# The opening of a chain of a delta-rule recurrence and two MLPs: its order, the first load of x, and matmuls of a blank tile

### What is the reference?

```python
def _attn_ref(q, k, v, beta) -> np.ndarray:      # (4, 8, 768, 48)
    B, H, S, D = q.shape
    k_n = k / (np.linalg.norm(k, axis=-1, keepdims=True) + 1e-06)
    state = np.zeros((B, H, D, D), dtype=np.float32)
    y = np.zeros_like(q)
    for t in range(S):
        kt, vt, bt = (k_n[:, :, t], v[:, :, t], beta[:, :, t, None])
        y[:, :, t] = np.einsum('bhd,bhde->bhe', q[:, :, t], state)
        v_old = np.einsum('bhde,bhd->bhe', state, kt)
        state = state + bt[:, :, :, None] * np.einsum('bhd,bhe->bhde', kt, vt - v_old)
    return y.astype(np.float32)

x = attn_out.transpose(0, 2, 1, 3).reshape(B * S, H * D)     # 3072 x 384
h = np.maximum(x @ w_in, 0.0)                                # d_ff 2048
x = (h * h) @ w_out
h = np.maximum(np.maximum(x @ w1, x @ w2), x @ w3)           # d_ff 768
out = h @ w_out2
```

### What was edited?

- The plan of the opening has another order: the second and third key products stand earlier, ScalarE's and VectorE's work for the roots and the norms of round 1 has places of its own, and the mask of the first query scores is applied after the first inverse.
- The points of round 1 begin at step 17 of tile 0 and end at step 29 (16 and 31 before).
- The first y is stored and read back as x in two halves, the high part by the queue of SyncE and the low part by that of ScalarE. Later x come in six pieces instead of two, each with a semaphore per 128 rows.
- A tile of zeros, `blank`, is multiplied by itself on TensorE into an otherwise unused bank: 8 times at the start, 11 before X of round 0, 3 before each T, V, R and Y until the first H, and 12 before that H.
- GpSimd's scaling of the first values waits for four steps of the inverse.
- In the second MLP each of a tile's four result banks is signalled alone, and their copies are shared by ScalarE (even) and VectorE (odd).

The diff, cut to its core (left out: declarations of semaphores and of `blank`, waits renamed to match, and the split of the result signal `yo_set` into two):

```diff
--- before.py
+++ after.py
...
@@ -155,14 +158,14 @@
         def chain(r):
             more = r + 1 < NR
-            out = [("X", r), ("T", r)]
             if r:
+                out = [("X", r), ("T", r)]
                 out += [("K", 2 * r + 2), ("K", 2 * r + 3), ("root", r + 1)] if more else []
                 for s in (2 * r, 2 * r + 1):
                     out += [("Q", s), ("R", s), ("V", s), ("Y", s), ("S", s)]
                 return out
-            return out + [("lo", 0), ("V", 0), ("K", 2), ("lo", 1), ("Y", 0), ("S", 0), ("Q", 1), ("R", 1), ("lo", 2),
-                          ("K", 3), ("root", 1), ("V", 1), ("Y", 1), ("S", 1)]
+            return [("X", 0), ("T", 0), ("mask", 0), ("K", 2), ("V", 0), ("K", 3), ("lo", 0), ("Y", 0), ("S", 0), ("lo", 1), ("Q", 1),
+                    ("R", 1), ("lo", 2), ("V", 1), ("root", 1), ("Y", 1), ("norm", 1), ("S", 1)]
         def feed(t):
             out = []
@@ -186,14 +189,14 @@
                     at += 1
             return out + work[at:]
-        plan = [("K", 0), ("K", 1), ("root", 0), ("Q", 0)] + chain(0) + [("x", 0)]
+        plan = [("K", 0), ("K", 1), ("root", 0), ("norm", 0), ("Q", 0)] + chain(0) + [("x", 0)]
         for t in range(NR):
             steps = feed(t)
             if t == 0:
-                for i, n in ((3, 3), (9, 4), (15, 5), (21, 6)):
+                for i, n in ((1, 3), (9, 4), (16, 5), (23, 6)):
                     steps.insert(i, ("lo", n))
             if t + 1 < NR:
-                begin, end = (16, 31) if t == 0 else (2, 27)
+                begin, end = (17, 29) if t == 0 else (2, 27)
                 steps = merged(steps, chain(t + 1), begin, end) + [("x", t + 1)]
             if t + 1 == NR:
                 for n in range(NW2):
@@ -205,11 +208,12 @@
         BANKS, BEFORE = {}, {}
-        ring = [w for w in plan if w[0] in ON_PE and w not in (("K", 2), ("K", 3))]
+        ring = [w for w in plan if w[0] in ON_PE and w not in (("Q", 0), ("K", 2), ("K", 3))]
         for i, w in enumerate(ring):
             BANKS[w] = (att[2 * i % 3], att[(2 * i + 1) % 3])
             BEFORE[w] = (ring[i - 2] if i >= 2 else None, ring[i - 1] if i >= 1 else None)
         BANKS["K", 2] = BANKS["K", 3] = (acc[0], acc[1])
+        BANKS["Q", 0] = (hid[0], hid[1])
 
...
@@ -255,11 +260,11 @@
                     if what == "V" and i % 2 == 0:
                         flush(i // 2, ("ttt", 2))
                         pe = max(pe, ve)
-                    pe += us[what] * (2 if i < 2 and what not in "HP" else 1)
+                    pe += 2.5 if w == ("X", 0) else us[what] * (2 if i < 2 and what not in "HP" else 1)
                 if what == "root":
                     flush(i, ("gather", 2))
-                    todo += [("norm", i, 0, 3.2)] + inverse_work(i)
-                    free["norm", i, 0] = max(pe, ve) + 1.0
+                    todo += [("norm", i, 0, 3.2)] * (i > 1) + inverse_work(i)
+                    free["norm" if i > 1 else "inv", i, 0] = max(pe, ve) + 1.0
                 elif what == "K" and i % 2 == 1:
                     todo += [("gather", i // 2, b, 1.9) for b in range(3)]
                     free["gather", i // 2, 0] = pe + 1.6
...
@@ -328,21 +333,26 @@
             def y_store(s):
                 at = s // 2 * TT_ + s % 2 * NG * P
                 for g in range(NG):
-                    for src, dst, done in ((y_hi, yh_v, yh_set), (y_lo, yl_v, yl_set)):
+                    for src, dst, done in ((y_hi, yh_v, yh_set), (y_lo, yl_v, yl_set))[:1 if s < 2 else 2]:
                         sp.wait_ge(done, 2 * s + g + 1)
                         for e in range(2):
                             rows = slice(CK * e, CK * e + D)
                             sp.dma_start(dst[(e + g) % 2][:, :, at + P * g:at + P * g + P],
                                          src[rows, g].bitcast(F32).rearrange("d (n b) t -> d n (b t)", b=NB)
-                                         ).then_inc(st_y, 16)
+                                         ).then_inc(st_y if s > 1 else st_y0[0], 16)
+
+            def x_first(j):
+                sp.wait_ge(st_y0[0], N_ST // 2 * (j + 1))
+                cols = slice(NG * P * j, NG * P * j + NG * P)
+                sp.dma_start(x_hi[:, :, cols].bitcast(F32), xh_v[:, :, cols]).then_inc(ld_x0, 16)
             def x_load(t):
-                sp.wait_ge(st_y, N_ST * 2 * (t + 1))
-                if t:
-                    sp.wait_ge(h_p, NF * t)
+                sp.wait_ge(st_y, N_ST * 2 * t)
+                sp.wait_ge(h_p, NF * t)
                 cols = slice(t * TT_, t * TT_ + TT_)
-                sp.dma_start(x_hi[:, :, :].bitcast(F32), xh_v[:, :, cols]).then_inc(ld_x, 16)
-                sp.dma_start(x_lo[:, :, :].bitcast(F32), xl_v[:, :, cols]).then_inc(ld_x, 16)
+                for k in range(KM):
+                    sp.dma_start(x_hi[:, k, :].bitcast(F32), xh_v[:, k, cols]).then_inc(ld_x[k], 16)
+                    sp.dma_start(x_lo[:, k, :].bitcast(F32), xl_v[:, k, cols]).then_inc(ld_x[k], 16)
             def x2_store(t):
                 sp.wait_ge(xo_set, t * KM + KM)
@@ -356,9 +366,9 @@
                 sp.dma_start(z_raw[t % 2][:, :, :], x2_v[:, :, t * TT_:t * TT_ + TT_]).then_inc(ld_z[t % 2], 16)
             def out_store(t):
-                sp.wait_ge(yo_set, t * NSUB + NSUB)
                 res = x_out[:, :].rearrange("p (s m) -> p s m", s=NSUB)
                 for s in range(NSUB):
+                    sp.wait_ge(yo_set[s % 2], NSUB // 2 * t + s // 2 + 1)
                     j, g = s // 2, s % 2
                     for b in range(NB):
                         sp.dma_start(out_v[t, NB * g + b, j], res[CK * b:CK * b + CK, s, :]).then_inc(st_out, 16)
@@ -393,10 +403,12 @@
                     if i + 2 < NS:
                         qb_load(i + 2)
                     y_store(i)
-                elif what == "x":
+                    if i < 2:
+                        x_first(i)
+                elif what == "x" and i:
                     x_load(i)
                 elif what == "weights2" and i == 0:
-                    sp.wait_ge(st_y, N_ST * NS)
+                    sp.wait_ge(st_y, N_ST * (NS - 2))
                     sp.wait_ge(s_set, 2 * NS)
                     for n in range(NW2):
                         src, raw, hi, lo = pieces2[n]
@@ -416,7 +428,7 @@
         @block.gpsimd
         def _(pool):
-            for buf in (tt[:, :, :], st[:, :, :, :]):
+            for buf in (blank[:, :], tt[:, :, :], st[:, :, :, :]):
                 nc.gpsimd.memset(buf, 0.0).then_inc(zeros_set, 1)
             def scaled_values(s):
...
@@ -484,9 +497,29 @@
                     ae.wait_ge(v_p, 4 * s + 2 * g + 2)
                     copy(vr[:, g], of_bank(BANKS["V", s][g][:, 0:NP * D], D)).then_inc(v_set, 1)
+            def y_stored(s):
+
+                if 1 <= s <= 2:
+                    ae.wait_ge(st_y0[0], N_ST // 2 * s)
+                elif s:
+                    ae.wait_ge(st_y, N_ST * (s - 2))
+
+            def low_first(s):
+                yl_v = x1_lo.rearrange("(n x d) c -> x d n c", x=2, d=D)
+                for g in range(NG):
+                    at = NG * P * s + P * g
+                    ae.wait_ge(yl_set, 2 * s + g + 1)
+                    for e in range(2):
+                        nc.scalar.dma_start(yl_v[(e + g) % 2][:, :, at:at + P],
+                                            y_lo[CK * e:CK * e + D, g].bitcast(F32).rearrange("d (n b) t -> d n (b t)", b=NB)
+                                            ).then_inc(st_y0[1], 16)
+                ae.wait_ge(st_y0[1], N_ST // 2 * (s + 1))
+                cols = slice(NG * P * s, NG * P * s + NG * P)
+                xl_v = x1_lo.rearrange("(k p) c -> p k c", p=P)
+                nc.scalar.dma_start(x_lo[:, :, cols].bitcast(F32), xl_v[:, :, cols]).then_inc(ld_x0, 16)
+
             def result_high(s):
-                if s:
-                    ae.wait_ge(st_y, N_ST * s)
+                y_stored(s)
                 for g in range(NG):
                     ae.wait_ge(y_p, 4 * s + 2 * g + 2)
                     copy(y_hi[0:CK + D, g], of_bank(BANKS["Y", s][g][0:CK + D, :], CK)).then_inc(yh_set, 1)
@@ -550,6 +583,8 @@
                     values(i)
                 elif what == "Y":
                     result_high(i)
+                elif what == "S" and i < 2:
+                    low_first(i)
                 elif what == "weights2":
                     weights2(i)
                 elif what == "H":
@@ -572,17 +607,17 @@
             def high2(i):
                 ae.wait_ge(max_set, 2 * i + 2)
                 if i >= 2:
-                    ae.wait_ge(acc2_p, i - 1)
+                    ae.wait_ge(acc2_p, NSUB * (i - 1))
                 copy(act_hi[:, i % 2, :], act[:, i % 2, :]).then_inc(hh_set, 1)
             def output(t):
-                ae.wait_ge(acc2_p, NF2 * t + NF2)
                 if t:
                     ae.wait_ge(st_out, 16 * NSUB * NB * t)
                 else:
```

(77 more changed lines are left out.)

### Where does the old version spend its time?

The page is one execution under the profiler, slowest core; times in us unless marked ns, Lnnn a source line. Parts: engine busy times, 40 slices in busy tenths (PEclk is TensorE's granted clock), DMA queues, the critical chain, the costliest instruction groups (busy, mean ns, idle before and its releaser), DMA issues.

```text
span 945.7 us, 22265 instructions
## 1 busy us (share of the span) xinstructions
PE 856.3 (91%) x9916; PEld 716.7 (76%) x9916; DVE 467.0 (49%) x641; ACT 324.7 (34%) x535; POOL 157.2 (17%) x114
## 2 busy tenths in 40 slices
PE   3055598999999999999999999999999999999996
PEld 3054487788877878788878887888888888888885
DVE  5985996884886288538831111213223232323221
ACT  3321243345434443443343345642121212221211
POOL 1000231232332132213222223330000000000000
PEclk9997798999999999999999999999999999999998
DMA  9415301451225132403230218002020202010001
GB/s 285 137 46 146 96 2 43 128 169 35 80 61 167 35 99 73 134 19 103 80 124 19 69 38 320 12 1 100 1 67 1 67 1 53 15 31 3 17 18 33
DMA packets 46384, 69.21 MB, mean 73 GB/s; under 512 B 4560, under 2 KB 29008, under 8 KB 45904
## 3 DMA queue, kind: packets, MB, share of 16 engines
q1 hardware_dynamic: 46288, 67.78, 24.0%
HBM read 48.89 MB, written 18.87 MB: 72 GB/s over the span
## 4 chain that ended last, share of the span: by engine, by line
PE 85%; DVE 6%; DMA 4%; issue 2%; SPq 1%; ACT 1%; POOL 1%; POOLq 0%; ACTq 0%; DVEq 0%
PE att L830 31%; PE hid L830 28%; PE acc L830 25%; DMA x_lo<-x_lo_scratch 2%; DVE gb L619 1%; POOL act_lo L434 1%; SPq L335 1%; DMA ka<-in_k_t 1%; DMA w_raw<-in_w 1%; DVE rw L662 1%; DVE tb L666 1%; DVE rw L691 1%; DMA x_lo_scratch<-y_lo 0%; DVE tt L712 0%; ACT act_hi L450 0%
## 5 line engine op out<-in xcount | busy, mean ns | idle before, releaser
L434 POOL TENSOR_TENSOR act_lo<-act,act_hi 128x512 fp32r<-128x512 f32 x96 | 136.6, 1423 | 383.7 <-ACT act_hi L450 383.7
L450 ACT ACTIVATE act_hi<-act 128x512 fp32r<-128x512 f32 x132 | 83.3, 631 | 247.8 <-DVE act L818 143.7
L830 PE MATMUL hid<-x_hi,w_in_hi 128*128 128x512 f32 x288 | 118.6, 412 | 13.3 <-DMA x_lo<-x_lo_scratch 13.3
L830 PE MATMUL acc<-act_hi,w_out_hi 128*128 128x512 f32 x288 | 117.1, 407 | 1.7 <-POOL act_lo L434 1.1
L830 PE MATMUL hid<-x_lo,w_in_hi 128*128 128x512 f32 x288 | 114.9, 399 | 0.0
L830 PE MATMUL hid<-x_hi,w_in_lo 128*128 128x512 f32 x288 | 114.5, 398 | 0.0
L830 PE MATMUL acc<-act_hi,w_out_lo 128*128 128x512 f32 x288 | 112.5, 391 | 0.0
L830 PE MATMUL acc<-act_lo,w_out_hi 128*128 128x512 f32 x288 | 112.4, 390 | 0.0
L818 DVE TENSOR_TENSOR act<-att,act 128x512 f32<-128x512 f32 x54 | 37.3, 692 | 141.7 <-PE att L830 141.7
L509 ACT ACTIVATE act<-hid 128x512 f32<-128x512 f32 x96 | 57.4, 597 | 140.1 <-PE hid L830 137.5
L830 PEld LDWEIGHTS hid<-x_hi,w_in_hi 128*128 128x128 f32 x288 | 55.5, 193 | 27.7 <-DMA x_lo<-x_lo_scratch 15.2
(11 more groups left out here) (115 smaller groups left out, 1461.4 us busy)
## 6 DMA issues: line engine op xcount, KB each, us to landing
kb<-in_k_t SPq DMA_DIRECT2D x24, 192.0 KB, 3.3
qb<-in_q_t SPq DMA_DIRECT2D x24, 192.0 KB, 3.4
bv<-in_v_tok SPq DMA_DIRECT2D x12, 384.0 KB, 3.1
kn<-in_k_tok SPq DMA_DIRECT2D x12, 384.0 KB, 3.3
x_hi_scratch<-y_hi SPq DMA_DIRECT2D x48, 96.0 KB, 2.5
x_lo_scratch<-y_lo SPq DMA_DIRECT2D x48, 96.0 KB, 2.2
x_hi<-x_hi_scratch SPq DMA_DIRECT2D x6, 768.0 KB, 4.4
x_lo<-x_lo_scratch SPq DMA_DIRECT2D x6, 768.0 KB, 6.0
```

The source lines that it names most:

```text
L434: nc.gpsimd.tensor_tensor(act_lo[:, i % 2, :], act[:, i % 2, :], act_hi[:, i % 2, :].bitcast(F32), ALU.subtract).then_inc(gl_set, 1)
L450: return nc.scalar.activation(dst, src, ACT.Copy, scale=scale)
L830: return nc.tensor.matmul(dst, lhsT, rhs, start=start, stop=stop)
```

### How long did it take before?

| | |
|---|---|
| median of three executions | 947.51 us |
| the profiled execution | 947.5 us |
| its span in the profile | 945.7 us |
| PE busy (TensorE matmul) | 856.3 us, 91% of the span |
| DVE busy (VectorE) | 467.0 us, 49% |
| ACT busy (ScalarE) | 324.7 us, 34% |
| POOL busy (GpSimd) | 157.2 us, 17% |
| PE busy, 0 to 20 us | 7.64 us |
| PE busy, 20 to 50 us | 0 us |
| PE busy, 50 to 100 us | 25.53 us |
| PE busy, 100 to 165 us | 56.77 us |
| granted TensorE clock, 80 to 90 / 90 to 100 / 100 to 120 / 120 to 140 us | 0.53 / 0.67 / 0.72 / 1.00 |

### What was predicted before the run?

VectorE's transposed inverse for round 1 was taken to bound the opening. From 947.5 us, 10 us for round 1's earlier start and 1 us at the last copies, less 0.5 us for denser points, gave 937.0 us, range 931 to 942 us.

### Did it help?

Change in run time: +1.1%.

| | before | after |
|---|---|---|
| median | 946.75 us (4 executions) | 956.78 us (4 executions) |
| all executions | 945.45 to 948.41 us | 956.55 to 957.45 us |
| profiled execution / its span | 947.5 / 945.7 us | 956.8 / 955.0 us |
| its mean granted TensorE clock | 0.977 | 0.951 |

The changed kernel is slower: the ratio of after to before is 1.0106, with a 95% interval of 1.0088 to 1.0125. The forecast was 937.0 us.

A forecast was written before the change was run, and what follows sets the result against it.

The forecast's parts named there:

- less 0.5 us for round 1's denser points: Term for round 1's small matmuls on TensorE lying closer together: 0.5 us taken off the forecast gain.
- The opening's gain: Term for the stretch before round 1's first point: VectorE's transposed inverse ready near 128.1 us, round 1 starting there, 10 us gained.
- two of VectorE's waits: VectorE before round 1's inverse: 5.85 us idle behind three gathers and 2.19 us ahead of the state, both to go.
- 2 us more: Estimate on VectorE before round 1: 2 us for one gather moved into an earlier pause and a faster TensorE there.
- the gain of x and the blanks: First hidden block on TensorE: x in halves and blank matmuls start it near 92 us, gain mostly hidden behind VectorE.
- some 3 us: TensorE before round 1: ready by about 125 us, so some 3 us of the gain becomes a new wait.
- The end: Term for the last result copies, 0.77 us for two, now shared by two engines: 1 us gained.
- The way to the other side: Slower case: blanks delay dependent steps, round 1's denser points stall TensorE, its clock falls there; about 951 us, slower chance 0.03.

### Why was the prediction wrong?

The main cause of the slowdown is VectorE's order in round 1. VectorE does the norms and the inverse of round 2, which that round's first small matmuls wait for, behind the right side (values less old values) of step 3, where it did them from behind the right side of step 2. It then sits idle for 14.0 us among round 1's points (the groups of small matmuls that stand between those of the MLP), and TensorE waits 6.25 us for round 2's inverse and restarts at a lower clock, 0.62 in the next 10 us against 1.00 before. With this order alone put back, and all of TensorE's order as in the changed kernel, the kernel took 941.9 instead of 956.8 us.

The Trainium skill says that the queues of ScalarE, VectorE and GpSimd are strictly first in, first out ("PSUM — Partial Sum Buffer", section "Engine vs sequencer instructions"). The trace agrees: VectorE stood idle for 14.0 us while round 2's gathers, which end at 160.33 us, left work that it could have done: with the order put back it began that work at 162.47 instead of 183.62 us.

- **The step that failed: "less 0.5 us for round 1's denser points".** The forecast carried the gain of round 1's start to the end of the kernel and took 0.5 us off for points that lie closer together. It followed VectorE's work as far as round 1's inverse and no further, although the order of that engine is computed from the same plan. From round 1's first point to round 2's the changed kernel took 15.74 us more than before, and to round 3's another 3.15 us. The denser points alone, put into the kernel before, cost 3.2 us (949.88 against 946.68 us; 1.3 to 5.4 us by the interval). Together with the move of the last weight piece from step 21 to 23 of the first tile they tipped the kernel's planning model, and that cost 15 to 17 us more: 941.9 us with the order put back, 940.1 us with only the piece put back. With the spread of the points put back the kernel took 937.5 us.
- **The opening's gain was too large, but of the right kind.** The forecast took two of VectorE's waits and 2 us more (a gather moved into an earlier pause, a faster TensorE) off the time at which round 1 starts, and had its first point start at 128.1 us, 10 us of gain; it started at 135.12 us, 3.8 us earlier than before. The account by VectorE's timelines: it began to transpose round 0's inverse 51.36 - 48.81 = 2.55 us earlier; its waits from there to the inverse of round 1 fell from 13.29 to 9.59 us, which is 3.70 us; the mask of the first query scores, moved here, added 1.3 us; the inverse of round 1 took 35.86 instead of 33.96 us. That leaves 3.05 us, and the end of the transposition moved from 138.15 to 134.97 us, 3.18 us. The two waits named in the forecast did go, from 8.04 to 0.88 us, but the others rose from 5.25 to 8.71 us, which took back more than the 2 us.

The waits that grew in the opening, in VectorE's timeline after:

```profile
66.72 1.96 DVE L654 STREAM_TRANSPOSE gb<-am 128x1024 f32<-128x1024 f32 x1 [2.16 <-ACT am L463]
...
71.79 1.02 DVE L787 TENSOR_TENSOR st<-att,st 112x384 f32<-112x384 f32 x2 [1.93 <-PE att L880]
...
79.72 1.02 DVE L778 TENSOR_TENSOR bv<-bv,att 128x384 f32<-128x384 f32 x2 [2.40 <-PE att L880]
```

The first is that of the gather that moved into an earlier pause; it waits for the copies of its key products. The other two are for TensorE, whose granted clock is 0.50 from 71 to 82 us. Without any blank matmul the first two waits are there all the same (2.37 and 2.19 us), and the third is 0.75 us, as it was before the change.

- **That the gain of x and the blanks would be mostly hidden was right, and its size was luck.** The forecast said that the first MLP's hidden block could start at about 92 us, that VectorE would still be the limit, and that some 3 us would become a wait. The block started at 98.50 us, and TensorE waited 3.23 us at round 1's first point; both ends of that wait came some 7 us later than forecast. Without any blank matmul the hidden block started at 98.48 us and the kernel took 955.5 us.
- **The end was undersized.** Sharing the last result copies was put at 1 us; the stretch behind the last matmul fell by 2.67 us.
- **The way to the other side was half seen.** The forecast named blanks that push each step back, stalls in round 1's denser points and a clock that falls there as the way to a slower kernel, and gave slower a chance of 0.03. Stalls and a lower clock are in the trace, but mostly as a consequence of VectorE's order: TensorE's long wait was for round 2's inverse, one round later. The blanks had no part that shows in the time.
- **What the sum comes to.** In the profiled executions the kernel lost 9.3 us: 3.8 us less up to round 1's first point, 15.7 us more to round 2's, 3.2 us more to round 3's, 3.1 us less from there to the last matmul, and 2.7 us less behind it. The 3.1 us are not shown to be the change's: with only the denser points put into the kernel before, that stretch took 628.0 us, against 631.6 us before and 628.5 us after.

### What carries over to other kernels?

Where an engine's order is computed by a model in the kernel, a change of one position is a change of the whole order; print the order of every engine before and after, and compare it for the rounds behind the change too, not only up to the first limit. Follow a gain to the next hand-over of the same kind: here the first round's inverse came 3.2 us earlier and the second's 13.4 us later. Work that one engine does in the pauses of another is put off when the planned pauses shrink below the block that has to fit into them. A fixed place for the block kept it early here (941.9 us); smaller blocks were not tried.

### What did the runs show of the hardware that had not been expected?

**The clock was low in a stretch that was busy.** Windows of the changed kernel in the opening (PE, PEld, DVE, ACT, POOL busy, granted clock, DMA share, GB/s), and behind them the first of them in the kernel without blanks:

```profile
71.00:82.00 11.00, 10.46 (x197) 9.67 (x195) 6.79 (x8) 0.00 (x0) 0.00 (x0) 0.50 0.64 194
82.00:93.00 11.00, 8.61 (x262) 7.99 (x258) 9.88 (x14) 2.10 (x5) 1.48 (x1) 0.94 0.57 152
93.00:98.50 5.50, 0.00 (x0) 0.00 (x1) 5.50 (x6) 0.00 (x0) 0.00 (x0) 0.87 0.67 215
98.50:104.00 5.50, 5.50 (x13) 4.34 (x14) 4.95 (x18) 1.23 (x2) 0.00 (x0) 0.51 0.00 0
```

```profile
71.00:82.00 11.00, 7.08 (x256) 6.62 (x254) 8.06 (x10) 0.87 (x2) 0.00 (x0) 0.96 0.74 219
```

From 71 to 82 us the engine shows 10.46 us of work, points of round 0 and blank matmuls, and the granted clock is 0.50, its lower level of 1.2 GHz. From 82 us it is mostly at the upper level. The 12 blank matmuls in front of the hidden block end at 92.95 us; 5.54 us without work follow, and the hidden block begins at 0.51 all the same, as it did before the change (0.52 from 105 to 111.5 us). Without the blanks the stretch from 71 to 82 us has less work and a clock of 0.96, and its 64 query products took 2.18 instead of 3.68 us. Whether the blanks lowered the clock there is open: two other kernels with them showed 0.65 and 0.79, in one execution each.

**GpSimd's multiply delayed a VectorE product beside it by the same time, large or small.** VectorE and GpSimd in the kernel before, in the two engines' timelines:

```profile
19.95 1.48 POOL L428 TENSOR_TENSOR bv<-bv,nmx 128x768 f32<-128x768 f32 x1 [16.73 <-DVE nmx L639]
19.98 2.52 DVE L643 TENSOR_TENSOR prod<-rdb 128x1024 f32<-128x1024 f32 x1
```

And in the changed kernel, where GpSimd's scaling waits for four steps of the inverse:

```profile
17.55 1.23 DVE L678 TENSOR_TENSOR prod<-rdb 128x1024 f32<-128x1024 f32 x1
...
20.77 1.48 POOL L440 TENSOR_TENSOR bv<-bv,nmx 128x768 f32<-128x768 f32 x1 [17.41 <-DVE rw L697]
20.92 1.36 DVE L697 TENSOR_TENSOR rw<-tb,gb 128x18 f32<-128x18 f32 x1
```

The product fell from 2.52 to 1.23 us, and a product of 18 elements a partition, which took 0.18 us before, now takes 1.36 us. The wait moved and about 1.2 us of it remained. The Trainium skill states that one pair of ports to the on-chip memory is shared by VectorE and GpSimd as an exclusive lock, held for a whole instruction, as when the VectorE instruction has two inputs in that memory and the GpSimd one reads it ("SBUF — State Buffer", section "SBUF: two separate sides"); these four durations agree with it. Not every VectorE instruction is delayed. Before the change the same multiply also ran beside the low part of y, one of whose inputs (`att`) is a result bank of TensorE:

```profile
68.01 1.48 POOL L428 TENSOR_TENSOR bv<-bv,nmx 128x768 f32<-128x768 f32 x1 [46.59 <-DMA bv<-in_v_tok]
...
68.39 1.29 DVE L760 TENSOR_TENSOR y_lo<-att,y_hi 112x512 fp32r<-112x512 f32 x2 [1.27 <-ACT y_hi L450]
```

That pair took 1.29 us, as it did at 90.27 us with no multiply beside it.
